# One sequence mixer and two projection layers: first layer in uneven blocks, unrolled, with merged attention tasks

## The diff under test

Layer 1 is tiled in 7 blocks of 2, 3, 3, 4, 4, 4 and 4 chunks instead of 8 blocks of 3; the program has no hardware loops any more, every step is written out. Attention keeps 3 slots of buffers that go round by the chunk number, whatever the block. On TensorE and VectorE the two scores tasks, the two tasks carry and state, and the two values tasks of a chunk follow each other directly instead of having layer 1 steps between them. The first plan covers 2 chunks instead of 3. The output gate is loaded by blocks and goes through one Sigmoid a block on ScalarE, instead of one Exp a chunk, and VectorE takes the reciprocal of the norm (8 numbers a row) instead of that of the scale (320 numbers a row). VectorE takes three of the low parts of w_in that were GpSimd's, GpSimd the two of w_out that were VectorE's; w_out is loaded in four parts. The split tiles of layer 1 have 3 slots instead of 4.

```diff
-T = 384
-CPB = T // L
-NBLK = B * S // T
 NCH = B * S // L
 CPS = S // L
+HALF, CPH = S // 2, S // 2 // L
+BLOCKS = (2, 3, 3, 4, 4, 4, 4)
+NBLK = len(BLOCKS)
+FIRST = [sum(BLOCKS[:b]) for b in range(NBLK + 1)]
+BLOCK_OF = [b for b in range(NBLK) for _ in range(BLOCKS[b])]
+CMAX = max(BLOCKS)
+T = CMAX * L
 DM = H * D
...
-HID_BANKS, GF_SLOTS, G_SLOTS = 2, 4, 4
+SLOTS = 3
+PLAIN = BLOCKS[0]
+HID_BANKS, GF_SLOTS, G_SLOTS = 2, 3, 3
...
-        att += [[("scores", c, 0)], [("scores", c, 1)], [("carry", c)], [("state", c)],
-                [("values", c, 0)] + more * [("gate", c + 1, 0)],
-                [("values", c, 1)] + more * [("gate", c + 1, 1)] + [("finish", c, 0)],
-                [("finish", c, 1)] + more * [("pack", c + 1, 0)],
-                [("finish", c, 2)] + more * [("pack", c + 1, 1)] + later * [("prepare", c + 2)]]
...
+def first_plan():
+
+    steps = [("prepare", 0), ("prepare", 1), ("gate", 0, 0), ("gate", 0, 1), ("scores", 0), ("carry", 0),
+             ("gate", 1, 0), ("gate", 1, 1), ("values", 0), ("scores", 1), ("finish", 0, 0), ("finish", 0, 1),
+             ("prepare", 2), ("carry", 1), ("values", 1), ("gate", 2, 0), ("gate", 2, 1), ("pack", 2, 0),
+             ("finish", 1, 0), ("finish", 1, 1), ("pack", 2, 1), ("prepare", 3)]
+    return steps + [("turn", 0), ("turn", 1)]
+
+
+def chunk_groups(ch):
+
+    more, later = ch + 1 < NCH, ch + 2 < NCH
+    return [[("scores", ch)], [("carry", ch)],
+            [("values", ch)] + more * [("gate", ch + 1, 0)],
+            more * [("gate", ch + 1, 1)] + [("finish", ch, 0)],
+            [("finish", ch, 1)] + more * [("pack", ch + 1, 0)] + later * [("prepare", ch + 2)],
+            more * [("pack", ch + 1, 1)]]
+
+
...
+    chunks = range(FIRST[b + 1], FIRST[b + 2])
+    att = [g for ch in chunks for g in chunk_groups(ch)]
+    both, done = [], 0
     for n, m in enumerate(head):
         both.append(m)
+        if n == 1:
+            both.append(("sigmoid", b + 1))
...
+    turns = [("turn", ch) for ch in chunks]
+    both += turns[:2] + tail[:1] + turns[2:] + tail[1:]
+    return both + [("rows_out", b)]
...
+ACT_PIECES = {("gate", 0, 1): (2, 3), ("gate", 1, 1): (3, 5), ("gate", 2, 1): (5, 6), ("pack", 2, 1): (6, 10)}
+DVE_PIECES = {("carry", 0): (2, 3)}
+POOL_PIECES = {("prepare", 2): (3, 5), ("prepare", 3): (5, 10)}
...
+                    pe.wait_ge(qk_loaded[c], QK_LOADS * nth)
+                    for g in range(NG):
+                        ps = task(f"scores{g}", ch)
+                        for k in range(HG):
+                            h = g * HG + k
+                            ins = pe.matmul(ps[:, k * L:(k + 1) * L], kt[0:KR, c, h, :], qt[0:KR, c, h // KH, :],
+                                            start=True, stop=True)
+                        ins.then_inc(scored, 1)
                 if kind == "carry":
+                    ps = task("carry", ch)
                     pe.wait_ge(state_ready, ch + 1)
...
+                    ps = task("state", ch)
                     pe.wait_ge(v_weighted, ch + 1)
...
+                            pe.wait_ge(x_ready, FIRST[b + 1])
+                        ins = pe.matmul(ps[:, 0:cols], w[:, a, f], xs[:, x, 0:cols], start=(m == 0), stop=(m == 7))
...
+            def sigmoid(b):
+
+                n = BLOCKS[b]
+                act.wait_ge(o_loaded[b % 2], 16 * (b // 2 + 1))
+                act.activation(og[:, b % 2, 0:n, :], og[:, b % 2, 0:n, :], ACT.Sigmoid).then_inc(o_done, 1)
+
+            sigmoid(0)
...
-                    dve.wait_ge(eo_done, ch + 1)
-                    link(dve.scalar_tensor_tensor(out=scale[:, :, :], in0=eo[:, c, :, :], scalar=1.0,
-                                                  in1=norm[:, :].unsqueeze(2).to_broadcast([128, H, D]),
-                                                  op0=ALU.add, op1=ALU.mult))
-                if kind == "finish" and step[2]:
-                    heads = slice((step[2] - 1) * HG, step[2] * HG)
-                    link(dve.reciprocal(scale[:, heads, :], scale[:, heads, :]))
-                if kind == "finish" and step[2] == 2:
-                    wait(dve, turned_out, ch - CPB + 1)
-                    link(dve.tensor_tensor(y[:, c, 0:DM].rearrange("p (h d) -> p h d", h=H), inner[:, :, 0:D],
+                    link(dve.reciprocal(norm[:, :], norm[:, :]))
+                    dve.wait_ge(o_done, b + 1)
+                    link(dve.tensor_tensor(scale[:, :, :], og[:, b % 2, at, :].rearrange("p (h d) -> p h d", h=H),
+                                           norm[:, :].unsqueeze(2).to_broadcast([128, H, D]), ALU.mult))
+                if kind == "finish" and step[2] == 1:
+                    wait(dve, turned_out, FIRST[b])
```

More of the change, by code:

```diff
@@ L277, in build @@
         alpha_loaded = sem("alpha_loaded")
-        wp_loaded = sem("wp_loaded")
+        wp_loaded = [sem(f"wp_loaded{n}") for n in range(4)]
         w_high = sem("weights_high")
@@ L455, in _ @@
+            load_o(1)
+            sp.wait_ge(u_stored[1], B * 16)
+            for ch in range(SLOTS, NCH):
+                load_chunk(ch)
+                load_u(ch)
+                if ch == FIRST[1] + SLOTS - 1:
+                    load_o(2)
+                for b in range(NBLK - 2):
+                    if ch == min(FIRST[b + 2] + SLOTS, NCH) - 1:
+                        store_rows(b)
+                        if b + 3 < NBLK:
+                            load_o(b + 3)
             sp.wait_ge(x_ready, NCH)
@@ L456, in _, with load_x2 @@
             sp.wait_ge(v_weighted, NCH)
-            def load_x2(p, b2, after):
-                sp.wait_ge(rows_stored, 32 + 32 * after)
-                cols = bass.ds(b2 * T2, T2)
+            def load_x2(p, b2):
+                after = next(b for b in range(NBLK + 1) if FIRST[b] * L >= (b2 + 1) * T2)
+                sp.wait_ge(rows_stored, 32 * after)
+                cols = slice(b2 * T2, (b2 + 1) * T2)
                 sp.dma_start(xin[p][:, 0:2, :], x1_d[0:256, cols].rearrange("(a q) t -> q a t", q=128)
@@ new lines, in drained, with task @@
+            def drained(n):
+                part, ch = TASKS[n]
+                if part in ("scores0", "scores1"):
+                    return prob_done, NG * ch + int(part[-1]) + 1
+                if part in ("values0", "values1"):
+                    return inner_in, NG * ch + int(part[-1]) + 1
+                if part == "state":
+                    return state_ready, 1 + ch + 1
+                return (carried_in if part == "carry" else x_ready), ch + 1
+            def task(part, ch):
+                n = TASKS.index((part, ch))
+                if n >= RING_BANKS:
+                    pe.wait_ge(*drained(n - RING_BANKS))
+                return ring[n % RING_BANKS]
@@ L574, in attention @@
-                    ins.then_inc(values_out, 1)
+                    if ch < PLAIN:
+                        pe.wait_ge(nat_loaded[c], 16 * nth)
+                    else:
+                        pe.wait_ge(v_packed, ch - PLAIN + 1)
+                    for g in range(NG):
+                        ps = task(f"values{g}", ch)
+                        if ch < PLAIN:
+                            pe.wait_ge(prob_done, NG * ch + g + 1)
+                            for k in range(HG):
+                                h = g * HG + k
+                                v = VO + h * DE
+                                ins = pe.matmul(ps[:, k * 3 * DE:k * 3 * DE + DE], prob[:, h, :], nat[:, c, v:v + DE],
+                                                start=True, stop=True)
+                        else:
+                            pe.wait_ge(prob_split, NG * (ch - PLAIN) + g + 1)
+                            for k in range(HG):
+                                h, o = g * HG + k, k * 3 * DE
+                                v = v_parts[:, h, :, :].rearrange("p n d -> p (n d)")
+                                pe.matmul(ps[:, o:o + 3 * DE], high(prob[:, h, :]), v, start=(k == 0), stop=False,
+                                          skip_group_check=True)
+                                pe.matmul(ps[:, o:o + 2 * DE], high(prob_r[:, h, :]), v[:, 0:2 * DE], start=False,
+                                          stop=False, skip_group_check=True)
+                                ins = pe.matmul(ps[:, o:o + DE], prob_3[:, h, :], v[:, 0:DE], start=False,
+                                                stop=True, skip_group_check=True)
+                        ins.then_inc(values_out, 1)
@@ L659, in _ @@
             pe.wait_ge(w2_split, 9)
-            def pair(i, more):
-                for b in range(2):
-                    for f in range(J2):
-                        for m in range(3):
-                            if f or m:
-                                hidden2(b, 2 * i + b, f, m)
-                        if f:
-                            project2(b, 2 * i + b, f - 1)
-                    if not b or more:
-                        hidden2((b + 1) % 2, 2 * i + b + 1, 0, 0)
```

(148 more changed lines are left out.)

683 lines of the change are left out of this document (287 added, 396 removed).

## The computation

```python
for t in range(S):                                   # B, H, S, D = 4, 8, 768, 40
    m_new = np.maximum(f_gate[:, :, t] + m, i_gate[:, :, t])
    f_stab = np.exp(f_gate[:, :, t] + m - m_new)
    i_stab = np.exp(i_gate[:, :, t] - m_new)
    m = m_new
    C = f_stab[:, :, None, None] * C + i_stab[:, :, None, None] * np.einsum('bhd,bhe->bhde', vt, kt)
    n = f_stab[:, :, None] * n + i_stab[:, :, None] * kt
    h_tilde = np.einsum('bhde,bhe->bhd', C, qt)
    denom = np.maximum(np.abs(np.einsum('bhd,bhd->bh', n, qt)[:, :, None]), 1.0)
    y[:, :, t] = h_tilde / denom / (1.0 + np.exp(-o_gate[:, :, t]))
...
h = x @ w_in                                         # layer 1: 3072 x 320 by 320 x 2048
x = (np.maximum(h, 0.0) + alpha * np.minimum(h, 0.0)) @ w_out
h = np.maximum(np.maximum(x @ w1, x @ w2), x @ w3)   # layer 2: 320 x 768 each
out = h @ w_out2
```

## Where the time went without the edit

| | |
|---|---|
| median of 3 runs | 798.08 us |
| profiled execution: its time, its span | 796.36 us, 794.5 us |
| mean granted TensorE clock, as a share of full speed | 0.985 |
| TensorE busy with matmuls | 751.2 us (95% of the span) |
| VectorE busy | 534.7 us (67%) |
| ScalarE busy | 298.5 us (38%) |
| GpSimd busy | 185.9 us (23%) |
| DMA: bytes moved, mean rate | 55.92 MB, 70 GB/s |
| VectorE, reciprocals of the scale in the loop | 2 a chunk, 1147 ns each |
| TensorE busy between 494 and 545 us (last block) | 49.25 of 51.00 us |
| first matmul of layer 1 in the chain of waits | 60.98 us after the start |

### One profiled run, no edit

The page is one execution under the profiler, slowest core; times in us unless marked ns, Lnnn a source line. Parts: engine busy times, 40 slices in busy tenths (PEclk is TensorE's granted clock), DMA queues, the critical chain, the costliest instruction groups (busy, mean ns, idle before and its releaser), DMA issues.

```text
span 794.5 us, 13951 instructions
## 1 busy us (share of the span) xinstructions
PE 751.2 (95%) x4658; PEld 700.2 (88%) x4658; DVE 534.7 (67%) x882; ACT 298.5 (38%) x685; POOL 185.9 (23%) x202
## 2 busy tenths in 40 slices
PE   1559999999999999999999999999999999999997
PEld 1549999999999999999999999898888888888886
DVE  7597997997997997997997995844242332434222
ACT  3534435535535525525526534631111212121211
POOL 5392342342342342342442410000000000000000
PEclk9968999999999999999999999999999999999999
DMA  6980321321321321321320007220010202000000
GB/s 198 273 249 10 104 94 36 107 86 37 107 84 37 113 78 39 114 75 40 116 72 25 0 0 225 68 79 27 32 42 1 73 0 73 0 34 1 33 1 33
DMA packets 37144, 55.92 MB, mean 70 GB/s; under 512 B 3329, under 2 KB 27458, under 8 KB 36738
## 3 DMA queue, kind: packets, MB, share of 16 engines
q1 hardware_dynamic: 36690, 54.57, 21.5%
q10 hardware_dynamic: 432, 1.06, 0.5%
HBM read 47.65 MB, written 7.96 MB: 70 GB/s over the span
## 4 chain that ended last, share of the span: by engine, by line
PE 69%; DVE 19%; issue 5%; DMA 4%; SPq 1%; ACT 1%; DVEq 0%; ACTq 0%; POOL 0%
PE bank L641 25%; PE bank L598 15%; DVE scale L937 4%; PE bank L614 4%; PE bank L534 3%; PE bank L616 3%; PE bank L615 3%; PE bank L654 3%; PE bank L656 3%; PE bank L655 3%; DMA wout_raw<-in_w_out 2%; DVE g_full L966 2%; DVE g_lo L954 2%; PE bank L619 2%; PE bank L618 2%
## 5 line engine op out<-in xcount | busy, mean ns | idle before, releaser
L598 PE MATMUL bank<-x_split,w_hi 128*128 128x384 f32 x640 | 183.0, 351 | 0.7 <-ACT x_split L739 0.7
L598 PE MATMUL bank<-x_split,w_lo 128*128 128x384 f32 x384 | 130.8, 341 | 0.0
L598 PEld LDWEIGHTS bank<-x_split,w_hi 128*128 128x128 f32 x640 | 119.1, 191 | 2.8 <-DVE g_full L966 1.8
L774 ACT ACTIVATE g_hi<-g_full 128x384 fp32r<-128x384 f32 x128 | 66.6, 520 | 125.4 <-DVE g_full L966 125.4
L954 DVE TENSOR_TENSOR g_lo<-g_full,g_hi 128x384 fp32r<-128x384 f32 x128 | 89.4, 698 | 21.3 <-ACT g_hi L774 20.4
L758 ACT ACTIVATE g_full<-bank 128x384 f32<-128x384 f32 x128 | 62.4, 487 | 98.2 <-PE bank L598 97.9
L1003 DVE TENSOR_TENSOR best<-bank,first_of_max 128x512 f32<-128x512 f32 x36 | 24.9, 691 | 108.2 <-PE bank L641 81.3
L614 PE MATMUL bank<-g_hi,wproj 128*128 128x384 f32 x256 | 93.9, 367 | 2.4 <-DVE g_lo L954 1.8
L966 DVE SCALAR_TENSOR_TENSOR g_full<-g_full,beta,bank 128x384 f32<-128x384 f32 x128 | 77.7, 607 | 16.2 <-ACT g_full L758 16.2
L616 PE MATMUL bank<-g_hi,wproj 128*128 128x384 f32 x256 | 86.6, 338 | 0.0
L615 PE MATMUL bank<-g_lo,wproj 128*128 128x384 f32 x256 | 86.4, 337 | 0.0
(11 more groups left out here) (115 smaller groups left out, 1487.8 us busy)
## 6 DMA issues: line engine op xcount, KB each, us to landing
u_bcast<-u_scratch SPq DMA_DIRECT2D x24, 512.0 KB, 4.3
kvo<-in_kvo SPq DMA_DIRECT2D x24, 484.0 KB, 3.4
out<-final SPq DMA_DIRECT2D x6, 640.0 KB, 3.5
layer_scratch<-rows SPq DMA_DIRECT2D x8, 384.0 KB, 2.4
q_t<-in_q_t SPq DMA_DIRECT2D x24, 120.0 KB
k_t<-in_k_t SPq DMA_DIRECT2D x48, 60.0 KB
wproj_raw<-in_w_out SPq DMA_DIRECT2D x1, 2560.0 KB, 17.7
w_raw<-in_w_max SPq DMA_DIRECT2D x2, 1152.0 KB, 9.2
```

The source lines that it names most:

```text
L598: ins = pe.matmul(ps[:, 0:T], w[:, a, f], xs[:, x, :], start=(m == 0), stop=(m == 7))
L774: act.activation(gh[:, j % G_SLOTS, :], gf[:, j % GF_SLOTS, :], ACT.Copy).then_inc(g_hi_done, 1)
```

## On the chip

The kernel needs nearly the same time, 0.42% less.

The changed kernel takes 792.98 us (median of 11 runs, 791.7 to 794.83) beside 795.95 us for the kernel before (11 runs on the same chips). The ratio is 0.9958, 95% interval 0.9942 to 0.9974: faster by 0.4%, 3 us, where 783 us had been forecast.

What follows compares the result with a forecast made beforehand. The prediction took TensorE to bound the kernel from about 61 us on. Columns 2, merged tasks 6, start 4, and last block with loop edges 3 us sum to 15 us off, giving 783 us, range 770 to 797.

Steps and rivals of the forecast that it cites:

- Start of layer 1, 4 us: Before layer 1: it can start after two chunks instead of three, with other work now ahead of the second chunk's state; 4 us.
- Columns, 2 us: Layer 1 matmuls of 512 instead of 384 columns: sixteen chunks gain 0 to 5 us, block of two loses about 1; 2 us.
- last block with loops, 3 us: Last block, with more room for the splits of the second layer's weights, and the loop edges that go: 3 us together.
- Merged tasks, 6 us: TensorE between attention and layer 1: merging drops three switches a chunk over 22 chunks, 66 x 0.09 = 6 us.
- off the path in the steady stretch: Steady stretch: shorter reciprocals take some 2 us a chunk from VectorE, paying only for longer queues from merged tasks.
- The first block, 1 us for its narrow columns: First block, of two chunks of layer 1: it loses about 1 us, counted within the 2 us for columns.
- The prediction's own way to the other side: First block: TensorE waits there and at each merged task, with merged VectorE tasks and three slots; 802 us; 5% for slower.

## Afterwards

### Why the prediction was wrong

The forecast was 783 us, 15 us off, and the measurement gave 3 us. Below, "4 beside 4" is a block with 4 chunks of layer 1 and 4 of attention, w_out's splits are the subtractions that make its low part, and g_lo is the low part of the hidden features, which VectorE makes. The steps one by one:

- **Start of layer 1, 4 us: right in size.** The first matmul of layer 1 comes at 51.07 us instead of 60.98, with one chunk of attention left for later, which is some 4.8 us of TensorE's time (59.4 us a block less about 45 us of layer 1, by three). That leaves about 5 us.
- **Columns, 2 us, and last block with loops, 3 us: about right together.** The blocks of 4 beside 4 take 77.5 us, where four thirds of the new 58.50 us block are 78.0, so the 512 columns are worth 0.5 us a block, 1.6 us in three. (The forecast's "0 to 5 us" for sixteen chunks does not come out of its own rows: 256 x 0.175 / 3 and 256 x 0.233 / 4 are both 14.9 us a chunk.) The last block takes 59.71 us against four thirds of the old one, 62.65: 2.9 us.
- **Merged tasks, 6 us: the mechanism was read from half of the switch.** The first layer 1 matmul after an attention task does cost 0.26 us instead of 0.17. But the last matmul of the attention task costs TensorE less: it is followed after 0.03 us, where its neighbours are 0.11 us apart. A merge gives up the one with the other, so, read at a scores task, it is worth about 0.09 - 0.08 = 0.01 us and not 0.09. With a merged plan alone in the kernel before, the kernel took 799.61 us, ratio 1.0052: each block grew from 59.4 to 60.2 us, and 0.5 us of this is a longer wait of TensorE for g_lo behind a turn. That VectorE's longer turn at attention is the reason is argued, not shown. In the changed kernel's block of 3 beside 3 these waits are gone, and so are the pauses of 0.56 us a block that the old kernel had at its loop's head (0.21 us) and at a turn (0.35 us); it takes 58.50 us, also with the long reciprocals back. So 0.56 of its 0.9 us are these pauses. Which part of the change removed them (no loops, the new order, the Sigmoid by blocks), no run tells, and the rest of the 0.9 us stays open. Over the 18 chunks of layer 1 behind the first block that have attention beside them, 0.3 us a chunk is about 5.5 us. That this comes near the 6 us of the forecast is luck, since the merge is not what gave it.
- **VectorE "off the path in the steady stretch", so that shorter reciprocals pay only for longer queues: half right.** With the two long reciprocals put back the kernel took 803.73 us, 11 us more (7.6 us by the profiled executions). None of it lies in the even blocks, 5.0 us in the block of 3 beside 4 and 4.0 us in the first; 1.4 us come back from an earlier start of layer 1.
- **The first block, 1 us for its narrow columns: this is the step that failed.** The sum let it run at TensorE's own pace, and counted pieces of weights only ahead of layer 1, not inside its first block. It took 59.97 us, where its two chunks of layer 1 (31 us) and three of attention (14 us) are 45 us. TensorE waits 5.7 us for GpSimd and 3.5 us for g_lo; and it runs at clock 0.50 for the 6.2 us from 51.07 and the 5.4 us from 69.00, which costs half of 11.6 us, 5.8 us. 45 + 9.2 + 5.8 = 60.0. The old kernel's first block took 62.3 us for one more chunk of layer 1, and lost only 2.9 us, to the clock: a mean of 0.68 over the 9 us from 61 on is 5.8 us at the half clock.

The main cause that the 3 us are not 15 is the four splits of w_out that stand inside the first block, 13.2 us of GpSimd between 54.7 and 67.9 us. In the old kernel GpSimd did two of them from 47.5 to 54.1 us, before layer 1 started, and VectorE the other two from 61.6 to 64.7 us, in half of GpSimd's time. Now layer 1 starts at 51.07 us, and all four run on GpSimd inside its first block. With them left out (the high part of w_out multiplied in place of the low one, so that TensorE's work stays) the kernel took 784.48 us, ratio 0.9856 (0.9822 to 0.989), and the first block 49.7 us instead of 60.0, with every later block as it was. TensorE's waits in the block fell from 9.2 to 3.0 us, and what the half clock cost from 5.8 to 1.7 us, together the 10.3 us. Some 1.4 us of this are not the splits' doing: the clock was 0.50 for 3.4 us from the start of layer 1 there, until 53.2 us, and for 6.2 us in the changed kernel, and the splits start only at 54.7 us. By the medians, ratio 0.9856 against 0.9958, the splits are worth about 8 of the 12 us that are missing; the two intervals allow some 5 to 11.

Moving three of the four further down the block gave 794.73 us and a first block of 61.0 us: the 5.7 us wait went and the waits for g_lo rose to 10.3 us. With blocks of 2, 2, 3, 3, 3, 3, 4 and 4 chunks the second one, 2 beside 3 without any split, took 47.6 us, where TensorE has 45 us to do and VectorE is busy for 41.6; so there is little room for a delay on the way from VectorE to GpSimd and back. No run has the splits on VectorE, where one took 1.6 us in the old kernel and not 3.3, or at a place of the block where VectorE does not start an instruction with two SBUF inputs beside them; whether they would be cheap there stays open.

By the traces the splits act in three ways; no run takes them apart. They stand ahead of the low part of the probabilities and of the decayed state in GpSimd's queue: VectorE stood idle for 7.4 us, until 70.7 us, for the decayed state. They slow VectorE: the subtraction with both inputs in SBUF took 1.72 and 2.85 us beside them and 0.69 and 1.03 us without. In the kernel with three splits moved this way was the main one: the addition of the state, 0.50 us in the changed kernel, took 2.6 us each of three times, beside a split that had started 0.14 us earlier, and VectorE was busy for 52.5 us in the first block, against 45.1 us in the changed kernel and 42.5 us without the splits. The Trainium skill, "SBUF — State Buffer", section "Who interferes with whom", states that a VectorE instruction with two SBUF inputs contends with a GpSimd instruction that reads SBUF, by an exclusive lock of the shared port; this case's trace agrees: the subtraction of 2.85 us ends at 61.13 us, 0.60 us, nearly its own length alone, after GpSimd has gone to its next instruction. And the idle TensorE drops to its lower clock: granted 0.50 from 64.12 us, while it waited, and still 0.50 for 5.36 us after it had work again. The Trainium skill, "TensorE: Matmul & The Clock Gate", section "What's actually happening", has two states of the clock, 1.2 and 2.4 GHz; the trace agrees, matmuls of 256 columns start 0.21 us apart at 51.5 us and 0.12 us apart at 59.5 us.

The prediction's own way to the other side, with TensorE waiting in the first block and at each merged task, named the right block and gave 802 us; it had the merged VectorE tasks as the reason, and not the splits.

### What to carry to other kernels

Work that an earlier start uncovers does not go away: before an overlap is begun earlier, list what the helper engines still have to do at that time, and price the first block by the chain through them and not by the busiest engine. When such work is moved, look at which instruction of VectorE starts beside it: three splits moved behind the decayed state cost as much through VectorE as they had in GpSimd's queue. A switch between two kinds of matmul is priced from the start before it to the second start after it, on both sides; one long gap is not its price. Where a block gets narrower beside the same side work, the second busiest engine can become the limit, and a saving there that is worth nothing in other blocks pays: the shorter reciprocals were worth 5.0 us in the block of 3 beside 4 and nothing in those of 3 beside 3 and 4 beside 4.

### What the runs showed of the hardware

- VectorE's subtraction of 128x512 with both inputs in SBUF took 0.69 us alone and up to 2.85 us beside GpSimd's splits, four times as long, while the product with an input from PSUM took 0.68 us in both. Its addition of 120x328 with both inputs in SBUF took 0.50 us alone and 2.58 to 2.60 us when a split of 2.36 us or so had started 0.14 us earlier.
- The pace of the fp32r matmuls, with 128x128 weights loaded for each, was 0.12 us at 256 columns, 0.147 us at 320, 0.175 us at 384 and 0.226 to 0.233 us at 512, so wide ones gain little per column: 0.47, 0.46, 0.46 and 0.44 to 0.46 ns.
- The change of ScalarE's function from Exp to Sigmoid and back cost two table loads of 1.28 us a block, with the next instruction at most 0.02 us behind each. ScalarE had room for them: the block of 3 beside 3 shows no wait of TensorE.
